# Two runs per group in layer 2, and attention of layer 1 by two pairs

**Trace summary.** The page is one execution under the profiler, slowest core; times in us unless marked ns, Lnnn a source line. Parts: engine busy times, 40 slices in busy tenths (PEclk is TensorE's granted clock), DMA queues, the critical chain, the costliest instruction groups (busy, mean ns, idle before and its releaser), DMA issues.

```text
span 853.8 us, 13225 instructions
## 1 busy us (share of the span) xinstructions
PE 841.0 (98%) x5020; PEld 716.7 (84%) x5020; DVE 435.7 (51%) x706; ACT 408.8 (48%) x864; POOL 253.6 (30%) x425
## 2 busy tenths in 40 slices
PE   8899999999999999999999999999999999999998
PEld 5789877887778777788888898898889898898986
DVE  5674656436653466523111565465664555654544
ACT  5766543435343444423433654465643555634533
POOL 4674256404552066504343130006030015000000
PEclk9999999999999999999999999999999999999999
DMA  8762254305443064213313462332552422622401
GB/s 296 247 210 96 76 177 153 114 1 182 146 141 113 13 227 139 87 63 123 136 50 122 147 236 87 106 154 87 197 209 87 147 113 87 240 93 96 164 1 74
DMA packets 40382, 111.80 MB, mean 131 GB/s; under 512 B 3840, under 2 KB 6784, under 8 KB 37248
## 3 DMA queue, kind: packets, MB, share of 16 engines
q1 hardware_dynamic: 40320, 110.97, 37.3%
HBM read 86.84 MB, written 24.12 MB: 130 GB/s over the span
## 4 chain that ended last, share of the span: by engine, by line
PE 92%; ACT 3%; DVE 2%; issue 2%; DMA 0%; POOL 0%; ACTq 0%; DVEq 0%; SPq 0%
PE h_ps L637 23%; PE y_ps L654 22%; PE h_ps L701 20%; PE y_ps L722 15%; PE st_ps L722 7%; PE st_ps L572 2%; PE st_ps L555 2%; ACT probs L821 1%; PE st_ps L561 1%; DVE probs L1083 1%; ACT turns L953 0%; PE st_ps L755 0%; DVE angles L1220 0%; ACT angles L957 0%; ACT g_both L861 0%
## 5 line engine op out<-in xcount | busy, mean ns | idle before, releaser
L654 PE MATMUL y_ps<-g_both,w_down 128*128 128x512 f32 (+1 forms) x960 | 213.1, 370 | 0.2 <-DVE g_both L1163 0.2
L701 PE MATMUL h_ps<-xc,mixed 128*128 128x384 f32 x1008 | 204.1, 337 | 1.5 <-ACT h L929 1.3
L701 PEld LDWEIGHTS h_ps<-xc,mixed 128*128 128x128 f32 x1008 | 180.8, 188 | 17.9 <-ACT h L929 1.8
L654 PEld LDWEIGHTS y_ps<-g_both,w_down 128*128 128x128 f32 x960 | 167.2, 188 | 32.2 <-issue 2.8
L637 PE MATMUL h_ps<-x_hi,w_up 128*128 128x512 f32 (+1 forms) x640 | 185.1, 373 | 0.0
L496 POOL COPY probsT<-probs 32x128 f32<-32x128 f32 x336 | 118.5, 353 | 166.8 <-DVE probs L1072 92.1
L722 PE MATMUL y_ps<-w_down,g 128*128 128x512 f32 x576 | 155.9, 394 | 0.2 <-DVE g L1232 0.2
L1163 DVE TENSOR_TENSOR g_both<-g_raw,g_both 128x512 fp32r<-128x512 f32 (+1 forms) x80 | 57.9, 724 | 149.0 <-ACT g_both L861 149.0
L637 PEld LDWEIGHTS h_ps<-x_hi,w_up 128*128 128x128 f32 x640 | 114.2, 188 | 22.0 <-issue 2.8
L637 PE MATMUL h_ps<-x_lo,w_up 128*128 128x512 f32 (+1 forms) x320 | 117.9, 369 | 0.0
L722 PEld LDWEIGHTS y_ps<-w_down,g 128*128 128x128 f32 x576 | 106.2, 188 | 13.5 <-DVE g L1232 0.6
(11 more groups left out here) (90 smaller groups left out, 745.2 us busy)
## 6 DMA issues: line engine op xcount, KB each, us to landing
mixed<-mixed_w SPq DMA_DIRECT2D x24, 1792.0 KB, 7.4
mixed_w<-stage SPq DMA_DIRECT2D x56, 256.0 KB, 2.1
qk_sb<-qk SPq DMA_DIRECT2D x36, 288.0 KB, 3.5
v_sb<-values SPq DMA_DIRECT2D x36, 256.0 KB, 4.0
w_raw<-w_in SPq DMA_DIRECT2D x32, 256.0 KB, 3.1
w_raw<-w_out SPq DMA_DIRECT2D x32, 256.0 KB, 3.6
x<-layer_out SPq DMA_DIRECT2D x3, 1536.0 KB, 11.6
layer_out<-y_out SPq DMA_DIRECT2D x4, 1024.0 KB, 5.0
```

The lines of the kernel that those rows point to most:

```text
L654: mm = pe.matmul(y_ps[m // 2][:, m % 2, 0:width], w_down[:, j, w, cols], g_both[:, r, g, 0:width], start=j == 0 and a == 0, stop=j == FT - ...
L701: mm = pe.matmul(h_ps[:, e % 2, 0:HALF], mixed[q % 2][:, e, w, kt], xc[:, e, x, kt], start=e in OPENS and kt == 0 and a == 0, stop=kt == K ...
```

**Timings so far.**

| what | value |
|---|---|
| time, median of 3 | 856.7 us (855.63 to 857.12) |
| the profiled execution: time, span | 855.63 us, 853.8 us |
| TensorE busy | 841.0 us, 98% of the span |
| VectorE, ScalarE, GpSimd busy | 435.7, 408.8, 253.6 us |
| TensorE busy in 100:475 / 475:550 / 550:800 / 800:854 us | all / 73.47 / all / 50.35 us |
| granted clock of TensorE | 1.0 in every stretch (2.4 GHz) |
| longest waits of TensorE, us in total, times | DVE probs L1083 3.9, 4; ACT h L929 1.3, 1 |
| TensorE's wait for the last group's activation (DVE g L1232) | 0.2 us, its weight loads 0.62 us |
| 12 matmuls of 512 columns away from attention, start to start | 2.72 us (230.76 to 233.48) |
| ScalarE `angles<-h` L948, `turns<-angles` L953, mean of one | 845, 847 ns |
| VectorE `angle` L1220, `times_cosine` L1226, mean of one | 1074, 1023 ns |
| GpSimd copy `probsT<-probs` L496, mean of one | 353 ns |

**Computes.**

```python
def _attn_ref(q, k, v):                       # 4 x 8 heads, 576 tokens, 64 features
    scores = scale * np.matmul(q, k.transpose(0, 1, 3, 2))
    mask = (rel >= 0) & (rel < 64)
    scores = np.where(mask, scores, -1000000000.0)
    scores = scores - np.max(scores, axis=-1, keepdims=True)
    attn = np.exp(scores)
    attn = attn / (np.sum(attn, axis=-1, keepdims=True) + 1e-09)
    return np.matmul(attn, v)

x = attn_out.transpose(0, 2, 1, 3).reshape(2304, 512)
h = x @ w_in;  g = np.maximum(0.01 * h, h);  x = g @ w_out      # layer 1: 512 -> 2048 -> 512
h = x @ w_in2; g = h * np.cos(h);            out = g @ w_out2   # layer 2: 512 -> 2048 -> 512
```

**Change tried.** In layer 2, a window does all seven products of a group and then all twelve down parts of the group before. ScalarE and VectorE finish the activation of a group within its own window, in a new order. In layer 1, from the third chunk on, two pairs of attention are done at once: 32 small matmuls of scores at step 22u, of values at step 22u + 34 (chunks have 128 steps, of three matmuls each). The last pair goes by blocks like the others. A second `probsT` takes the place of the third staging buffer of the mixed weights, and the steps at which these are prepared are spread otherwise.

```diff
YB = BIG // P
-GAPS = (2, 1, 2, 1, 2, 1, 3)
 GSLOTS = 3
...
 MIX_SUMS = 6
-MIX_HI = {8: (P1, P6), 14: (P2,), 19: (P7,), 24: (P5,), 26: (P4,), 31: (P3,)}
-MIX_LO = {10: (P1, P6), 16: (P2,), 21: (P7,), 26: (P5,), 28: (P4,), 33: (P3,)}
-STAGES = 3
+MIX_HI = {8: (P1,), 12: (P6,), 16: (P2,), 21: (P7,), 25: (P5,), 29: (P4,), 33: (P3,)}
+MIX_LO = {10: (P1,), 14: (P6,), 18: (P2,), 23: (P7,), 27: (P5,), 31: (P4,), 35: (P3,)}
+STAGES = 2
+UNIT = 22
+UNIT_VALUES = 34
 ON_DVE = 4
...
-    return c >= 2 and p < PAIRS - 1
+    return c >= 2
...
         turns = at("turns", AT_QK + 8 * KT * BIG + 12 * KH * HALF, [P, BIG])
-        stage_places = (AT_STAGE, AT_STAGE + 8 * KH * P, AT_WRAW + 12 * DM)
-        stage = [at(f"stage{k}", place, [P, 2, KH, P], F32R) for k, place in enumerate(stage_places)]
+        stage = [at(f"stage{k}", AT_STAGE + 8 * KH * P * k, [P, 2, KH, P], F32R) for k in range(STAGES)]
+        probsT2 = [probsT, at("probsT1", AT_WRAW + 12 * DM, [P, 4 * P])]
         angles = [at("angles0", AT_ACT, [P, BIG]), at("angles1", AT_GRAW, [P, BIG])]
...
                 if t < WSTAGES2:
+                    sp.wait_ge(pv_done, NPAIRS)
                     sp.wait_ge(mixed_stored[(PRODUCTS * FP - 1) % STAGES], 16 * ((PRODUCTS * FP - 1) // STAGES + 1))
...
                 pool.wait_ge(blocks_done, blocks_before(c, p) + 1)
-                pool.wait_ge(pv_done, g)
+                pool.wait_ge(pv_done, g if p == 0 else g - 1)
                 source = probs[:, (p + 2) % PRING, :].rearrange("q (t k) -> q t k", t=4)
-                target = probsT[:].rearrange("k (t q) -> k t q", t=4)
+                target = probsT2[p % 2][:].rearrange("k (t q) -> k t q", t=4)
                 for i in range(4):
...
             for c in range(2, N1):
-                for p in range(PAIRS - 1):
+                for p in range(PAIRS):
                     move_blocks(c, p)
...
         def _(pe):
-            def score_tiles(g, st):
+            def score_tiles(g, st, c0=0):
                 u = qk_sb[:, g % QRING, :]
...
                             q0 = P * i + TILE * a
-                            mm = pe.matmul(st[TILE * a:TILE * a + TILE, h, P * i:P * i + P], u[rows, q0:q0 + TILE],
+                            mm = pe.matmul(st[TILE * a:TILE * a + TILE, h, c0 + P * i:c0 + P * i + P], u[rows, q0:q0 + TILE],
                                            u[rows, QC + q0:QC + q0 + P], start=True, stop=True)
...
-            def value_tiles(g, st):
+            def value_tiles(g, st, c0=PAIR, blocks=probsT):
                 v = v_sb[:, g % VRING, :]
...
                             k0 = P * (2 * h + i) + TILE * a
-                            o0 = PAIR + P * i + TILE * a
+                            o0 = c0 + P * i + TILE * a
                             mm = pe.matmul(st[D * h:D * h + D, 0, o0:o0 + TILE], v[:, v0:v0 + D],
-                                           probsT[:, k0:k0 + TILE], start=True, stop=True)
+                                           blocks[:, k0:k0 + TILE], start=True, stop=True)
                 mm.then_inc(pv_done, 1)
+            def scores_of_two(c, u):
+                p = 2 * u
+                for k in (p, p + 1):
+                    pe.wait_ge(qk_in[k % QRING], 16 * (2 * c + k // QRING))
+                pe.wait_ge(scores_read, pair(c, p))
+                pe.wait_ge(o_copied, pair(c, max(p - 2, 0)) - PAIRS0)
+                if p == 0:
+                    pe.wait_ge(probsT_done, tensor_before(c, 0))
+                for k in (p, p + 1):
+                    score_tiles(k, st_ps, PAIR * (k % 2))
+            def values_of_two(c, u):
+                p = 2 * u
+                pe.wait_ge(scores_read, pair(c, min(p + 4, PAIRS)))
+                pe.wait_ge(o_copied, pair(c, p) - PAIRS0)
+                for k in (p, p + 1):
+                    pe.wait_ge(moved, blocks_before(c, k) + 1)
+                    pe.wait_ge(v_in[k % VRING], 16 * (2 * c + k // VRING))
+                    value_tiles(k, st_ps, PAIR * (k % 2), probsT2[k % 2])
...
                 p, r = k // STEP, k % STEP
+                if c >= 2:
+                    for u in range(PAIRS // 2):
+                        if k == UNIT * u:
+                            scores_of_two(c, u)
+                        if k == UNIT * u + UNIT_VALUES:
+                            values_of_two(c, u)
+                    return
                 if r == 0 and p <= PAIRS:
...
-                if q == 0:
-                    gaps = (1, 0, 1, 0, 1, 0, 1)
-                    downs = [(down_part, N1 - 1, FT - 2, m) for m in range(KT)]
-                elif q == 1:
-                    gaps = (1, 1, 1, 1, 2, 1, 3)
-                    downs = [(down_part, N1 - 1, FT - 1, m) for m in range(KT)]
-                    downs += [(down2_part, 0, 1, m) for m in range(YB)]
-                else:
-                    gaps = GAPS
-                    downs = [(down2_part, q - 2, 0, m) for m in range(YB)]
-                    downs += [(down2_part, q - 1, 1, m) for m in range(YB)]
-                done = 0
                 for e in range(PRODUCTS):
                     product(q, e)
-                    for part, *which in downs[done:done + gaps[e]]:
-                        part(*which)
-                    done += gaps[e]
+                if q == 0:
+                    for j in range(FT - LEAD, FT):
+                        for m in range(KT):
+                            down_part(N1 - 1, j, m)
+                else:
+                    for f in (1, 0):
+                        for m in range(YB):
+                            down2_part(q - 1, f, m)
...
                 window(q)
-            for q, f in ((GROUPS - 2, 0), (GROUPS - 1, 1), (GROUPS - 1, 0)):
+            for q, f in ((GROUPS - 1, 1), (GROUPS - 1, 0)):
                 for m in range(YB):
...
                     copy_transposed(c, p - 1, st_ps)
-                if r == 4 and p < PAIRS:
+                if c < 2 and r == 4 and p < PAIRS:
                     exps(c, p)
+                if c >= 2:
+                    for u in range(PAIRS // 2):
+                        if k == UNIT * u + 4:
+                            exps(c, 2 * u)
+                        if k == UNIT * u + 9:
+                            exps(c, 2 * u + 1)
                 i, slot = mix_slot(c, p, r)
...
                         mixed_hi(i, e)
-                if k == PAIRS * STEP + 4:
+                if c < 2 and k == PAIRS * STEP + 4:
                     copy_transposed(c, PAIRS - 1, st_ps)
...
                     act.wait_ge(g_ready, FT * N1)
-                n = tile_number(q, f)
                 act.activation(angles[f][:], h2[:, q % 2, f, :], ACT.Identity, scale=INV_2PI,
                                bias=0.25).then_inc(angle_in_done, 1)
+            def round_angle(q, f):
+                n = tile_number(q, f)
                 if n >= 1:
...
                 refill = i == FP - 1 and c + 1 < N2
-                if q >= 1:
-                    sine(q - 1, 1)
                 copy_p1(q)
-                if q >= 1:
-                    sine(q - 1, 0)
-                    g2_hi(q - 1, 1)
-                    g2_hi(q - 1, 0)
+                if c > 0 and i == 1:
+                    copy_y2(c - 1, 0)
+                    copy_y2(c - 1, 2)
+                if q == 1:
+                    copy_layer1(0)
+                    copy_layer1(1)
                 if refill:
...
                 copy_h11(q)
-                if refill:
-                    xc_hi(c + 1, P2)
+                if c > 0 and i == 1:
+                    copy_y2(c - 1, 4)
                 if q == 0:
...
                 if q == 1:
-                    copy_layer1(0)
-                    copy_layer1(1)
                     down2_hi(14)
-                if c > 0 and i == 1:
-                    for m in range(0, YB, 2):
-                        copy_y2(c - 1, m)
-                if q == 1:
                     down2_hi(15)
                 if refill:
+                    xc_hi(c + 1, P2)
                     xc_hi(c + 1, P7)
                     xc_hi(c + 1, P5)
+                angle_in(q, 1)
+                round_angle(q, 1)
+                angle_in(q, 0)
+                sine(q, 1)
+                round_angle(q, 0)
+                g2_hi(q, 1)
+                if refill:
                     xc_hi(c + 1, P4)
-                angle_in(q, 1)
-                angle_in(q, 0)
+                sine(q, 0)
                 if refill:
                     xc_hi(c + 1, P3)
+                g2_hi(q, 0)
...
                 window(q)
-            sine(GROUPS - 1, 1)
-            sine(GROUPS - 1, 0)
-            g2_hi(GROUPS - 1, 1)
-            g2_hi(GROUPS - 1, 0)
             for m in range(0, YB, 2):
...
-            def scale_mask(c, p, st):
+            def scale_mask(c, p, st, c0=0):
                 g = pair(c, p)
...
                     dve.wait_ge(mask_in, 16 * (c + 1))
-                dve.wait_ge(scores_done, g + 1)
```

(70 more changed lines are left out.)

**Estimate beforehand.** TensorE was taken to bound both changed stages. Gains of 3.8 us in layer 2, 3.3 in layer 1 and 0.6 at the end, less 0.5, made about 7.2 us: 849.5 us, range 846 to 854.

**After the run.** The edit cost 1.1% of the run time.

The changed kernel takes 865.92 us (median of 4, 863.74 to 867.89) against 856.17 us. The ratio over the runs is 1.0106 with an interval of 1.0089 to 1.0124: slower by 1.1%, where 7 us less had been forecast.

The account below looks back on a forecast made before the run.

Parts of the forecast that it names:

- TensorE's stream alone counts, as long as no new wait appears: Both changed stages: TensorE is busy throughout 100 to 475 and 550 to 800 us, so only shortening its stream helps.
- The rival I named, that ScalarE comes too late in every group of layer 2, ends at 861 us: Layer 2: activation chain overruns, 24 groups wait about 0.5 us, 12 us less 8 gained; slower overall given 0.07.
- Layer 2 gains 3 to 5 us: Layer 2: ending the alternation of products and down matmuls saves 0.13 to 0.2 us in each of 24 groups.
- The term for a steady group: Layer 2: a group of 42 products and 36 down matmuls falls from 15.73 to about 15.6 us.
- At the start of layer 2, 0.5 to 1 us are lost: Start of layer 2: no down matmuls stand between products yet; may lose 1 us, entered as 0.5 in the sum.
- Layer 1 gains 3.3 us: Layer 1, chunks three to five: fewer attention insertions and one tensor transpose less save about 1.1 us per chunk.
- Counting insertions: Layer 1: each attention insertion costs 0.24 us; chunks three to five go from eleven insertions each to eight.
- The last group's wait of 0.6 us goes: End of layer 2: the 0.6 us wait for the last activation vanishes because a whole down run lies ahead.
- GpSimd keeps up with the eighth pair: Layer 1: GpSimd's 16 extra copies of 0.35 us fit within 22 steps of 0.7 us for two pairs.

Follow-up runs that it names:

- the early loads: Changed kernel with both pairs' query and key loads issued together at the even pair, only the DMA queue's order differing: 850.21 us, ratio 0.9928.

**Why the prediction was wrong.**

I forecast 849.5 us, 846 to 854, and faster with a chance of 0.87. It took 865.92 us. The main cause: with two pairs at once, TensorE needs the queries and keys of the second pair 12 to 18 steps earlier than before, while their load keeps its place in the DMA queue, behind a load of values that waits for attention itself, and behind stores of mixed weights that the lost third buffer makes slower. TensorE waited 10.1 us in four places ahead of the scores (4.12, 2.93, 2.64 and 0.38 us) and then worked on at the lower clock, for 6.5 us more. With nothing changed but the place of that load in the queue, the kernel took 850.21 us instead of 865.92. With the third buffer put back instead, it took 855.37.

*TensorE's stream alone counts, as long as no new wait appears.* The first half was right, and the condition was where it failed. I asked of GpSimd, ScalarE and VectorE whether they keep up with two pairs, and never of the fifth engine, the one that issues the DMAs in order. The table of DMAs says how long a load takes once issued (3.5 us before, 3.7 after), and that had hardly changed; what had changed was when it is issued against when it is wanted. In the old kernel the load of the sixth pair of the third chunk was issued at 117.73 us, 19.6 us before its scores. In the new one it is issued at 125.06 us, 0.1 us after TensorE was ready for it. Part of this was in my own change to the steps: by moving the values from step 24 to step 34 it let the load of values that stands ahead go out 8.9 us later.

*The rival I named, that ScalarE comes too late in every group of layer 2, ends at 861 us.* It was meant as the way to a slower kernel, and the kernel did come out slower, but not by this. ScalarE was late in three groups of 24, and layer 2 as a whole lost nothing. No rival had the attention in it, where the whole loss lies: with the attention's change alone the kernel took 865.25 us.

*Layer 2 gains 3 to 5 us.* The term for a steady group was right: 15.6 us forecast, 15.54 measured, from 15.73. But the sum over 24 groups was wrong: from the first block product to the end only 0.6 us were gained, because the groups are not alike. The chain of activations did overrun in three of them. In groups 7 and 15 GpSimd splits the next chunk's x meanwhile, and most of VectorE's passes take 1.6 to 2.0 us instead of 0.96; the following groups lose 2.1 us each. With these splits left out, both stalls vanished and 4.1 us with them. The third is group 1. Its predecessor has a table load of ScalarE of 1.28 us in its chain, and it has only 24 down matmuls behind its products, which makes it 2.7 us shorter than a steady group (12.81 for 15.54 us), so ScalarE's copy is wanted that much sooner. Less the 1.4 us that ScalarE has to spare in a steady group, the two make 2.6 us, which is what the group loses. This is argued from the timeline and was not tested. Layer 2's change alone measured 856.22 us, a ratio of 0.9995.

*At the start of layer 2, 0.5 to 1 us are lost.* The place was right and the size too small: group 1 takes 18.16 us, 2.6 over the steady one.

*Layer 1 gains 3.3 us.* It gains more once the waits are away. With the early loads the first block product starts 4.9 us earlier than in the old kernel (459.78 for 464.71), although the first scores of the third chunk start 1.5 us later (91.36 for 89.88). That makes 6.4 us. The 1.5 us are not the change's: they are a stretch of lower clock at 33 to 37 us, behind a wait of 2.84 us for VectorE that every kernel here has. Only in the profiled execution of the old kernel the clock stayed whole there. With layer 2's change alone, which leaves layer 1 as it was, it fell too (granted clock 0.51 from 34 to 37 us), and the stretch took 7.66 us instead of 6.17. Counting insertions missed that a second block behind the first costs less than the first: 32 score matmuls take 1.03 us from start to start (107.34 to 108.37), where two times 16 took 1.20, and values 1.08 for 1.22. That is 0.31 us for each of twelve units, 3.7 us in all. With the 3.3 that I had counted it is a little more than the 6.4 measured.

*The last group's wait of 0.6 us goes.* It did: TensorE runs from 845.00 us to its end without a wait. But 0.62 us was the wait of its weight loads. TensorE's matmuls had stood for 0.2 us, and from start to start the place had cost 0.5 us (840.38 to 844.95, for 4.08).

*GpSimd keeps up with the eighth pair.* It did; no wait for it appears in the stretches from 100 us on.

The profiled executions add up so: 853.8 us, less 6.4 in layer 1 and 0.6 in layer 2, with 1.5 of lower clock at the start, gives 848.3, which is the span with the early loads; 10.1 of waits and 6.5 of lower clock give 864.9, and the span is 864.8.

The lower clock was no term of my sum at all. Behind the wait of 4.12 us the granted clock was 0.50 from 129 to 133 us, and 32 score matmuls took 1.99 us there and 1.10 us elsewhere. The Trainium skill, "TensorE: Matmul & The Clock Gate", Part 1, says that the array runs at 1.2 GHz once it has been idle and at 2.4 GHz once it has been busy for a while; these rows agree.

**What to carry to other kernels.**

When work is batched, ask for every input of the second half when it is wanted now and when it is issued, and walk through the in-order DMA queue as through an engine: a load that used to be early stands behind everything written ahead of it, waits included. A staging buffer given away for another purpose can show up far from its users, as a late load. And multiply a gain per group only by the groups in which nothing else runs; look at those at the chunk boundaries one by one.

**What the runs showed of the hardware.**

A wait of TensorE can cost more than its own length. In the changed kernel the granted clock was at its lower level behind idle times of 4.12, 2.93 and 2.64 us, and 10.1 us of waits cost 16.6 us. With three buffers it stayed full behind 1.70 and 1.41 us, and 3.5 us of waits put the first block product 3.3 us later than with the early loads (463.05 for 459.78).

The length of a wait alone does not say whether the clock falls, or when. With the attention's change alone it stayed full behind 2.30 us, and behind 3.73 us the 32 score matmuls still ran at full clock (1.10 us) and the twelve matmuls after them did not (4.61 us for 2.88). Behind the same wait of 2.84 us in layer 1 it fell in six of the seven profiled executions. Behind 1.7 us at the start of layer 2 it fell in the kernel with three buffers and stayed full in the other four that have this wait. So what a short wait costs behind itself varies from kernel to kernel and from one execution to the next.

VectorE's passes with two operands in SBUF went from 0.96 us to between 1.57 and 2.02 us while GpSimd ran subtractions of 128x768. They took 0.95 and 0.96 us in the 2.5 us between two of these, and 0.96 us throughout once the subtractions were cut to 128x16. The Trainium skill, "GPSIMD Engine Reference", Key points, says that GpSimd shares its SBUF interfaces with VectorE and contends with instructions that have two inputs in SBUF; these rows agree.
